# Block products of a delta-rule and routed-expert kernel reordered, last routing moved between them, token tiles turned by VectorE

## The diff under test

The seven products are put in another order, so that the five that touch the right half of the columns come first; the signs and the eviction (ScalarE copies, VectorE adds) are adapted. The gate of the last routing part stands after the fifth product of the last pair, its rank between the sixth and the seventh. Each expert's pad scatter has its own semaphore; before, the second expert waited for the pads of all others. A tile of tokens is loaded in five transfers into an interleaved layout that one 32x32-block transpose on VectorE turns, and w1 is loaded in a matching row order (four transfers in place of one). TensorE's three transposes per tile and ScalarE's copies go away, and the small copy of the marks moves to VectorE.

```diff
@@ -48,10 +48,11 @@
 HALF_N = (DM + NL) // 2
-PRODUCTS = ("a11*(b12-b22)", "a22*(b21-b11)", "(a11+a12)*b22", "(a21+a22)*b11", "(a12-a22)*(b21+b22)", "(a21-a11)*(b11+b12)", "(a11+a22)*(b11+b22)")
+PRODUCTS = ("a11*(b12-b22)", "(a11+a12)*b22", "(a21+a22)*b11", "(a21-a11)*(b11+b12)", "(a11+a22)*(b11+b22)", "a22*(b21-b11)", "(a12-a22)*(b21+b22)")
 NPR = len(PRODUCTS)
-COPIED = 2
-ADDED = NPR - COPIED
+COPIED = 3
+ADDED = NPR - 1
+LEFT_ONLY = 2
 MIXES = 5
@@ -136,6 +139,12 @@
         n = last + 2 * HB
+        right_done = PIECES - LEFT_ONLY * HB
+        out.extend(("mlp", g, i) for i in range(n, right_done))
+        out.append(("gate", NG, 0))
+        out.extend(("mlp", g, i) for i in range(right_done, right_done + HB))
+        out.append(("rank", NG, 0))
+        n = right_done + HB
     out.extend(("mlp", g, i) for i in range(n, PIECES))
@@ -188,8 +197,10 @@
         h2 = tiles[:, 0:NF2 * P].rearrange("p (m t) -> p m t", m=NF2)
-        xrow = tiles[:, 1024:1024 + ROW]
+        xq = tiles[:, 1024:1024 + DM].rearrange("p (t k i) -> p t k i", t=NB, k=KD)
+        xmark = tiles[:, 1024 + DM:1024 + DM + 2]
         xt2 = tiles[:, 1536:1536 + DM].rearrange("p (k t) -> p k t", k=KD)
+        QW = DM // NB
         y_sb = tiles[:, 2048:2048 + DM]
@@ -335,6 +346,20 @@
             return x2p[:, 1, :] if i < NG - 1 else hp[:, 0, :]
+
+        def load_expert(eng, e):
+
+            for q in range(NB):
+                eng.dma_start(w1_sb[e % NW][q * BS:(q + 1) * BS, :, :],
+                              w1[e, q * QW:(q + 1) * QW, :].rearrange("(k i) f -> i k f", k=KD)).then_inc(w_loaded[e], 16)
+            eng.dma_start(w2_sb[e % NW], w2[e].rearrange("(m p) n -> p m n", p=P)).then_inc(w_loaded[e], 16)
+
+        def load_tile(eng, first):
+
+            for q in range(NB):
+                eng.dma_start(xq[q * BS:(q + 1) * BS, :, :, :].rearrange("j t k i -> j t (k i)"),
+                              slots[first, q * QW:(q + 1) * QW].rearrange("(t j) c -> j t c", t=NB)).then_inc(tile_loaded, 16)
+            eng.dma_start(xmark, slots[first, MARKS:ROW]).then_inc(tile_loaded, 16)
@@ -427,26 +452,24 @@
                     wait(h_mm, 2 * HB * NG)
-                sp.dma_start(w1_sb[e], w1[e].rearrange("(k p) f -> p k f", p=P)).then_inc(w_loaded[e], 16)
-                sp.dma_start(w2_sb[e], w2[e].rearrange("(m p) n -> p m n", p=P)).then_inc(w_loaded[e], 16)
+                load_expert(sp, e)
...
             for e in range(NE):
-                if e < 2:
-                    sp.wait_ge(pads_scattered[e], 16 if e == 0 else 16 * (NE - 1))
+                sp.wait_ge(pads_scattered[e], 16)
                 count, end = first_tiles if e == 0 else experts_tiles(sp, e)
...
                     sp.wait_ge(mark_copied, i + 1)
-                    sp.dma_start(xrow, slots[bass.ds(j * P + e * REGION, P), :]).then_inc(tile_loaded, 16)
+                    load_tile(sp, bass.ds(j * P + e * REGION, P))
                 begin = end
...
             sp.wait_ge(mark_copied, begin + 1)
-            sp.dma_start(xrow, slots[(NE - 1) * REGION:(NE - 1) * REGION + P, :]).then_inc(tile_loaded, 16)
-            sp.wait_ge(tile_loaded, begin * 16 + 16)
+            load_tile(sp, slice((NE - 1) * REGION, (NE - 1) * REGION + P))
+            sp.wait_ge(tile_loaded, begin * TILE_DMAS + TILE_DMAS)
             sp.sem_inc(passed, 1)
@@ -480,8 +503,8 @@
                 b11, b12, b21, b22 = (wout4[:, :, c, n] for c in range(2) for n in (left, right))
-                for part, one, two, op in ((0, b12, b22, ALU.subtract), (1, b21, b11, ALU.subtract), (4, b21, b22, ALU.add),
-                                           (5, b11, b12, ALU.add), (6, b11, b22, ALU.add)):
+                for part, one, two, op in ((0, b12, b22, ALU.subtract), (3, b11, b12, ALU.add), (4, b11, b22, ALU.add),
+                                           (5, b21, b11, ALU.subtract), (6, b21, b22, ALU.add)):
                     pool.tensor_tensor(wb[:, part, :, :], one, two, op).then_inc(mixed, 1)
@@ -527,14 +550,13 @@
                 pool.indirect_dma_start(slots[:, :], bass.IndirectOffsetOnAxis(pad_i[:, e:e + 1].bitcast(U32), 0),
-                                        padrows[:, :], None).then_inc(pads_scattered[min(e, 1)], 16)
+                                        padrows[:, :], None).then_inc(pads_scattered[e], 16)
             pool.wait_ge(plan_step, PLAN)
...
             for e in range(NE):
-                if e < 2:
-                    pool.wait_ge(pads_scattered[e], 16 if e == 0 else 16 * (NE - 1))
+                pool.wait_ge(pads_scattered[e], 16)
                 count, end = first_tiles if e == 0 else experts_tiles(pool, e)
@@ -546,8 +568,7 @@
                 if e + NW < NE:
-                    pool.dma_start(w1_sb[e % NW], w1[e + NW].rearrange("(k p) f -> p k f", p=P)).then_inc(w_loaded[e + NW], 16)
-                    pool.dma_start(w2_sb[e % NW], w2[e + NW].rearrange("(m p) n -> p m n", p=P)).then_inc(w_loaded[e + NW], 16)
+                    load_expert(pool, e + NW)
@@ -590,9 +611,14 @@
                     act.wait_ge(x2_mm, NPR * pr + i + 1)
-                    cols = slice(HALF_N, 2 * HALF_N) if i == 0 else slice(0, HALF_N)
-                    act.copy(rows[:, s:s + 2, cols],
-                             x2p[:, (NPR * pr + i) % 2, 0:HALF_N].unsqueeze(1).broadcast_to([P, 2, HALF_N])).then_inc(x2_copied, 1)
+                    m = x2p[:, (NPR * pr + i) % 2, 0:HALF_N]
+                    if i == 0:
+                        ins = act.copy(rows[:, s:s + 2, HALF_N:2 * HALF_N], m.unsqueeze(1).broadcast_to([P, 2, HALF_N]))
+                    elif i == 1:
+                        ins = act.activation(rows[:, s, 0:HALF_N], m, ACT.Copy, scale=-1.0)
+                    else:
+                        ins = act.copy(rows[:, s + 1, 0:HALF_N], m)
+                    ins.then_inc(x2_copied, 1)
@@ -668,19 +694,10 @@
                         exps(gg)
-            exps(NG)
-
-            def copy_xt2(i):
-                act.wait_ge(transposed, i + 2)
-                act.copy(xt2, hp[:, 1, 0:DM].rearrange("p (k t) -> p k t", k=KD)).then_inc(xt2_ready, 1)
-                if not isinstance(i, int):
-                    act.wait_ge(mark_taken, i)
-                act.copy(mark[:, :], xrow[:, MARKS:ROW]).then_inc(mark_copied, 1)
...
             act.sem_inc(mark_copied, 1)
-            copy_xt2(0)
             begin = 0
@@ -688,7 +705,6 @@
                     act.activation(h2[:, NF2 // 2:, :], x2p[:, 1, :].rearrange("p (m t) -> p m t", m=4), ACT.Relu).then_inc(relu_hi, 1)
-                    copy_xt2(i + 1)
                 begin = end
@@ -791,23 +807,22 @@
                     dve.tensor_tensor(quads[:, m, 1:3, :], quads[:, m, 1:3, :], quads[:, m, 0:4:3, :], ALU.subtract).then_inc(sums_ready, 1)
-                elif f >= NF1 and (f - NF1) % HB == HB - 1 and (f - NF1) // HB >= COPIED:
+                elif f > NF1 + HB and (f - NF1) % HB == HB - 1:
                     i, pr = (f - NF1) // HB, 2 * g + pair
                     dve.wait_ge(x2_mm, NPR * pr + i + 1)
-                    if i == COPIED:
-                        dve.wait_ge(x2_copied, COPIED * (pr + 1))
-                    if ADDED * pr + i > COPIED:
-                        dve.wait_ge(x2_added, ADDED * pr + i - COPIED)
+                    if i < COPIED:
+                        dve.wait_ge(x2_copied, COPIED * pr + i + 1)
+                    if ADDED * pr + i > 1:
+                        dve.wait_ge(x2_added, ADDED * pr + i - 1)
                     m = x2p[:, (NPR * pr + i) % 2, 0:HALF_N]
...
                     left, right = slice(0, HALF_N), slice(HALF_N, 2 * HALF_N)
-                    for res, op in ([(first[:, right], ALU.add), (first[:, left], ALU.subtract)],
-                                    [(second[:, left], ALU.add), (second[:, right], ALU.subtract)],
-                                    [(first[:, left], ALU.add)], [(second[:, right], ALU.add)],
-                                    [(first[:, left], ALU.add), (second[:, right], ALU.add)])[i - COPIED]:
+                    for res, op in ([(first[:, right], ALU.add)], [(second[:, right], ALU.subtract)], [(second[:, right], ALU.add)],
+                                    [(second[:, right], ALU.add), (first[:, left], ALU.add)],
+                                    [(first[:, left], ALU.add), (second[:, left], ALU.add)], [(first[:, left], ALU.add)])[i - 1]:
                         ins = dve.tensor_tensor(res, res, m, op)
                     ins.then_inc(x2_added, 1)
-                    if i == COPIED:
+                    if i == 1:
                         dve.wait_ge(sums_ready, 2 * HB * (pr + 1))
@@ -824,7 +839,7 @@
-                dve.wait_ge(x2_added, ADDED * (2 * g + hi // 2))
+                dve.wait_ge(x2_added, ADDED * (2 * g + hi // 2) - LEFT_ONLY)
                 step(dve.tensor_reduce(top[:, p], lg[:, p, 0:NE], AX.X, ALU.max))
@@ -912,8 +927,6 @@
                         assign(gg)
-            gate(NG)
```

(53 more changed lines are left out.)

## What the kernel has to compute

```python
x = leaky(x @ w_in, 0.01) @ w_out            # 3072x384 -> 2048 -> 384
logits = x @ w_gate                          # 8 experts
e_idx = argmax(logits); gate_w = softmax(logits)[e_idx]
eom = sigmoid(x @ w_output_gate)
for e in range(8):
    mask = e_idx == e
    h = relu(x[mask] @ w1[e])                # 384 -> 1024
    out[mask] = gate_w * eom * (h @ w2[e])   # 1024 -> 384
```

## The kernel as it stood

| what | value |
|---|---|
| time, median of 3 runs | 1080.45 us (1079.91 to 1082.07) |
| profiled execution, its own time | 1080.13 us |
| profiled execution, span | 1078.3 us |
| TensorE matmul busy | 1030.6 us (96%) |
| VectorE busy | 463.0 us (43%) |
| GpSimd busy | 314.2 us (29%) |
| ScalarE busy | 204.2 us (19%) |
| mean granted TensorE clock | 0.972 of full speed |

### Profiler output for the unedited kernel

How to read it: one execution, slowest core, us unless ns; L and a number is a source line. 1 busy time by engine, 2 the same in 40 slices (tenths; PEclk the granted TensorE clock), 3 DMA queues, 4 the chain that set the end, 5 groups by cost and what they waited for, 6 DMA issues and landing times.

```text
span 1078.3 us, 23935 instructions
## 1 busy us (share of the span) xinstructions
PE 1030.6 (96%) x10139; PEld 905.9 (84%) x10139; DVE 463.0 (43%) x1035; ACT 204.2 (19%) x384; POOL 314.2 (29%) x424
## 2 busy tenths in 40 slices
PE   7689998999998999999999999998899999999996
PEld 6478988979997899989998999997678787878784
DVE  6727463384566547473738343545011111111110
ACT  4513122121411241123212111110101001010100
POOL 1458703830197008710682000101311110101010
PEclk9669998999999999999999999999999999999998
DMA  7703212220602050024000072003255221011110
GB/s 162 204 20 80 58 29 54 67 61 2 118 1 55 9 109 11 1 62 74 17 1 33 11 262 110 31 3 145 89 211 210 92 98 38 29 38 37 38 37 12
DMA packets 65082, 73.26 MB, mean 68 GB/s; under 512 B 23023, under 2 KB 53457, under 8 KB 64960
## 3 DMA queue, kind: packets, MB, share of 16 engines
q1 hardware_dynamic: 57616, 47.86, 18.1%
q0 software_dynamic: 6912, 23.89, 6.1%
q10 hardware_dynamic: 464, 0.20, 0.1%
HBM read 55.64 MB, written 12.09 MB: 63 GB/s over the span
## 4 chain that ended last, share of the span: by engine, by line
PE 82%; DVE 5%; POOL 5%; DMA 3%; issue 3%; ACT 1%; SPq 0%; POOLq 0%; DVEq 0%
PE x2p L1127 19%; PE hp L1099 18%; PE x2p L1250 13%; PE hp L1260 13%; PE att L1052 4%; PE att L1043 4%; PE att L1068 2%; PE att L986 2%; PE att L1063 2%; DMA late<-in_w_out 2%; POOL arena L313 2%; POOL arena L309 2%; PE hp L1233 1%; PE hp L986 1%; DVE late L789 1%
## 5 line engine op out<-in xcount | busy, mean ns | idle before, releaser
L1099 PE MATMUL hp<-xt,win 128*128 128x256 f32 x1152 | 261.4, 385 | 1.6 <-DVE arena L705 1.6
L1099 PEld LDWEIGHTS hp<-xt,win 128*128 128x128 f32 x1152 | 218.3, 192 | 31.6 <-issue 1.7
L1127 PE MATMUL x2p<-wb,late 128*128 128x200 f32 x1344 | 235.9, 334 | 0.6 <-DVE late L789 0.6
L1127 PEld LDWEIGHTS x2p<-wb,late 128*128 128x128 f32 x1344 | 226.7, 190 | 3.4 <-DVE late L789 0.9
L1250 PEld LDWEIGHTS x2p<-arena 128*128 128x128 f32 x1152 | 133.9, 194 | 6.9 <-ACT arena L675 0.8
L1250 PE MATMUL x2p<-arena 128*128 128x128 f32 x1152 | 134.2, 277 | 0.6 <-ACT arena L675 0.6
L1260 PE MATMUL hp<-arena 128*128 128x384 f32 x384 | 127.8, 486 | 0.0
L587 ACT COPY late<-hp 128x512 f32<-128x512 f32 x96 | 56.1, 584 | 321.9 <-PE hp L1099 321.9
L789 DVE SCALAR_TENSOR_TENSOR late<-late 128x512 f32<-128x512 f32 x96 | 76.8, 800 | 75.8 <-ACT late L587 75.2
L1260 PEld LDWEIGHTS hp<-arena 128*128 128x128 f32 x384 | 71.1, 190 | 44.5
L543 POOL DMA_INDIRECT out<-arena,token x28 | 27.9, 998 | 263.3 <-DVE arena L955 247.5
(11 more groups left out here) (164 smaller groups left out, 957.7 us busy)
## 6 DMA issues: line engine op xcount, KB each, us to landing
arena<-in_w SPq DMA_DIRECT2D x6, 1536.0 KB, 16.1
arena<-in_w POOLq DMA_DIRECT2D x6, 1536.0 KB, 9.1
arena<-slots SPq DMA_DIRECT2D x29, 201.0 KB, 2.4
arena<-in_qt SPq DMA_DIRECT2D x12, 384.0 KB, 6.5
xt<-arena SPq DMA_DIRECT2D x69, 48.0 KB, 2.0
late<-in_w_out SPq DMA_DIRECT2D x4, 768.0 KB, 8.6
win<-in_w_in SPq DMA_DIRECT2D x6, 512.0 KB, 4.1
win<-in_w SPq DMA_DIRECT2D x2, 1536.0 KB, 8.2
```

The lines of the kernel that those rows point to most:

```text
L1099: ins = pe.matmul(hp[:, m % 2, j * PAIR_T:(j + 1) * PAIR_T], win[:, k, f * P:(f + 1) * P], xt[:, (2 * g + pair) % 3, k, :], start=(k == 0) ...
L1127: ins = pe.matmul(x2p[:, (NPR * pr + i) % 2, 0:HALF_N], held, wb[:, i, m, :], start=(m == 0), stop=(m == HB - 1))
```

## Forecast, written ahead of the run

The prediction took TensorE, busy 96% of the span, to bound the kernel. Its terms, -9.2 - 4.5 - 1.35 + 1 + 1 = -13.05, led from 1080.45 to about 1067.4 us; it predicted 1067.5 us, range 1062.5 to 1073.5.

## Measured

The edit saved 1.2% of the run time.

The changed kernel takes 1069.51 us (median, 1064.25 to 1070.95, 4 runs) against 1080.88 us for the kernel before (1079.91 to 1082.07, 4 runs): ratio 0.988, 95% interval 0.9857 to 0.9903. The profiled execution has a span of 1067.3 us, against 1078.3 us.

What follows compares the result with a forecast made beforehand.

Steps and rivals of the forecast that it cites:

- the transposes: Expert stage: three transposes leave TensorE's order before each second product, 0.33 us per tile, 9.2 us saved over 28 tiles.
- the last routing: Between last addition and first row scatter: gate and rank move inside the last two products, 5.5 us becomes 1, saving 4.5.
- the second tile's wait: At the second tile, TensorE stood 1.35 us for a load waiting on every expert's pads; predicted to go.
- the five-piece load: Ahead of the first tile: five transfers in place of one, estimated to add 1 us.
- new waits: Allowance of 1 us for new waits, made beside the reordered products, which keep as many matmuls and additions.
- 3.6 us is enough for the turn: VectorE, between the output store's latest release (793.29) and the next tile (796.90): 3.6 us suffices for turn and copies.
- the turn at 0.74 us: VectorE's turn of 384 columns: about 0.74 us, by proportion from 1024 columns in 1.97 us.
- the step that credited the pads' semaphores: Second tile: its load waits for every expert's pads; removing that wait was claimed to save TensorE's 1.35 us.

## Review

### Why the prediction came out right, and where its terms were off

The prediction gave 1067.4 us as the sum of 9.2 us for the transposes, 4.5 us for the last routing and 1.35 us for the second tile's wait, less 1 us each for the five-piece load and for new waits. Measured were 1069.51 us, 11.4 us less by the medians and 11.0 us less by the traces (1078.3 to 1067.3). The main cause is the one it put first: the three transposes that stood in TensorE's order in every tile of the expert stage. From the first to the last tile's second product (the one with w2) the 27 tiles went from 292.88 to 285.56 us, -7.32 us. With the tile part alone (loads in five pieces, the turn, which is VectorE's transpose of a tile, and w1 in the matching row order) they took 286.91 us, and with the other parts alone (order of the products, last routing, pads) 292.88 us. The second cause is the hand-over, from the addition of the last block product to the first tile's second product: 24.48 to 19.84 us, -4.64 us.

| term, us | predicted | measured in the traces |
|---|---|---|
| transposes off TensorE | -9.2 | -9.2 (8.84 in 27 tiles, 0.38 at the first) |
| last routing inside the last products | -4.5 | -4.9 |
| wait for the second tile's load | -1.35 | -1.35 |
| first tile's load in five pieces | +1 | +2.6 |
| turn in place of the first tile's transposes and copy | in no term | -0.5 |
| new waits | +1 | +1.5 (late stores) |
| end of the execution | in no term | +1.0 |
| sum (measured: with 0.1 less in the first tile's first product) | -13.05 | -11.0 |

Three terms came out within about 0.4 us. That the allowance for new waits nearly met what late stores cost is luck, since it was made for another cause, and that the clock moved nothing is luck too (point 7).

1. Transposes off TensorE: mechanism and size right. An undisturbed tile takes 10.52 us in place of 10.85, over 27 tiles 8.8 us. With this part alone the kernel took 0.9943 of the time before (0.9921 to 0.9964).

2. "3.6 us is enough for the turn": this step failed in two tiles. The turn stood behind the release of the output store; that release came so late while expert weights were loading (VectorE waited 6.47 and 7.06 us for it) that the tiles took 10.98 and 11.58 us, 1.5 us lost. With the turn moved ahead of that wait both gaps went, a later tile lost 0.23 us to its own late load, and the 27 tiles took 284.27 us. The 1 us allowed for new waits nearly covered the size, but was put down to the reordered products, ahead of whose matmuls TensorE waited 0.6 us in all, before and after. The loss isn't the same in every execution: with more filler products ahead of the first tile, and the turn where the change puts it, it was 0.57 us in one tile. What made the stores later is in sight in the traces, but no run separated it: a store took up to 8.8 us from issue to landing, before up to 5.0 us, and over 10 us around the start of such a weight load the DMA engines are busy 0.85 of the time and move 180 GB/s, before 0.76 and 290 GB/s. (In the 10 us from the issue on, over three such loads, it is 192 to 207 GB/s against 301 to 304.) The tile's own short pieces run beside the weights. The two rows, kernel after and kernel before (start and end, length, busy time of TensorE's matmuls and weight loads, VectorE, ScalarE and GpSimd, then granted clock, DMA share and GB/s):

```profile
775.00:785.00 10.00, 10.00 (x62) 7.88 (x61) 1.97 (x5) 0.60 (x1) 4.29 (x6) 1.00 0.85 180
```

```profile
780.00:790.00 10.00, 10.00 (x62) 7.88 (x61) 1.31 (x2) 1.06 (x3) 2.81 (x3) 1.00 0.76 290
```

3. Last routing inside the last products: right. The first row scatter follows the last addition by 1.17 us (predicted: 1 us) in place of 5.50, and the tile load is issued 6.76 us after that addition in place of 11.67 us, 4.9 us earlier. The two rank products between the block products cost 0.5 us ahead of the last addition: with order, routing and pads changed alone, the last pair's block products took 20.10 us up to it in place of 19.59.

4. The five-piece load, put at 1 us: mis-sized. From its issue to its use it took 5.36 us (752.30 to 757.66) in place of 2.78 (757.23 to 760.01), 2.6 us more; over the five kernels that load so it took 4.98 to 5.40 us. The turn that follows is 0.5 us shorter than transposes and copy were (0.63 against 1.12 us); the prediction estimated the turn at 0.74 us, but neither it nor what it replaces stands in the sum. So the first expert matmul came 2.8 us earlier and not 4.9. SyncE alone issues for 1.85 us before the last transfer, and the pieces are short: 384 bytes to a token. The Trainium skill ("DMA: Bandwidth & Descriptors", Specifications) gives 512 bytes as the least for full rate. The slower load doesn't contradict that, but no run here changed the piece's size alone.

5. The wait of 1.35 us at the second tile: it went, but the step that credited the pads' semaphores fell for the kernel as changed. With the shared semaphore put back alone, the second tile's load was issued 3.7 us later and the second tile's first product still started 5.17 us after the first tile's second product (5.16 us in the changed kernel). The reason is the turn: TensorE's transposes stood ahead of the first tile's second product and held it up, VectorE's turn doesn't. With order, routing and pads changed and the transposes kept, the wait was gone too. So two parts of the change remove the same wait, and it counts once.

6. Not foreseen: the end. From the last tile's second product to the end it is 16.3 to 16.4 us in every kernel with the tile part and 15.4 us in both without it; the difference lies after the start of the last output store, 9.4 to 9.5 against 8.4 to 8.5 us. What fills it no record shows; it stays open.

7. Not foreseen: the clock. The first tile's first product ran at 0.50 of the clock for a part of its time, 7.25 us, as it had before (7.18 us). With order, routing and pads alone it ran at 1.00 in 5.62 us. The idle stretches ahead of it tell these apart: before, TensorE stood 2.42 us between filler products and then 1.40 and 0.57 us around the first tile's transposes; with the earlier routing alone the first of these shrank to 0.78 us; the slower tile load of the full change leaves TensorE idle for 4.1 us in one piece. A row from within that product, kernel before and kernel with order, routing and pads alone:

```profile
761.10:763.00 1.90, 1.87 (x9) 1.87 (x9) 0.00 (x0) 0.07 (x1) 1.35 (x2) 0.50 0.37 141
```

```profile
757.50:759.50 2.00, 2.00 (x18) 2.00 (x18) 0.00 (x0) 0.04 (x1) 1.47 (x2) 1.00 0.52 158
```

Filling the gap of the full change with products kept the clock at 1.00 and took 2.0 us off the hand-over (19.84 to 17.86 us), 1.6 us of it in that product. The Trainium skill ("TensorE: Matmul & The Clock Gate", Part 1) describes such a gate, 1.2 GHz after idleness and 2.4 GHz after steady work; the trace agrees, with 0.50 after 4.1 us of idleness and 1.00 where the gap was filled.

By the traces the parts alone give -4.36 us (tile part: hand-over +0.65, tiles -5.97, end +0.96) and -7.50 us (order, routing and pads: hand-over -7.55), together -11.86 us; the full change gives -10.98 us over the same stretches. The hand-over falls 2.3 us short of the parts' sum (-4.64 against -6.90): the parts share one wait, and the five-piece load takes back the full clock that the earlier routing had won. The tiles give 1.35 us more than with the tile part alone, since late stores cost less in that execution.

### What to carry to other kernels

On an engine that runs without gaps, an instruction costs the distance between its start and the next one's, in every round; taking it to an idle engine pays if its new place in that engine's order isn't behind a release that comes late at times. Two changes that remove the same wait are counted once. A transfer cut into more and shorter pieces costs nothing where it lies under a long product with time to spare, and costs in full where the engine waits for it: once as idle time, and again if the clock falls in that time.

### What the runs showed of the hardware

- A tile's load of 201 KB took 2.78 us from issue to use as one transfer, and 5.36 us as four transfers of 48 KB and one of 1 KB, issued one after the other by SyncE (1.85 us for the four, then 0.36 us).
- Four issues of 384 KB by GpSimd took 2.29 us, one of 1536 KB 0.81 us. Weights in the new form, with the short tile loads beside them, moved 192 to 207 GB/s over the 10 us from their issue, before 301 to 304 GB/s.
- After 4.1 us without work the granted clock fell to 0.50 in the first expert product, and after gaps of 2.42, 1.40 and 0.57 us (kernel before) as well; after gaps of 0.78, 1.35 and 0.57 us (order, routing and pads alone) it stayed at 1.00.
- When the clock falls differs from run to run. In the changed kernel the first 1.7 us of that product still have a mean of 0.77. With the shared semaphore put back, TensorE idled about as long (4.28 us), the clock had fallen within that idle stretch, and the product took 8.37 us in place of 7.25.
